# Up-projection of the second perceptron: high and low half of x in one 512 column matmul, partial sums kept in one bank, parts added on GpSimd

## The diff under test

The quarter products of a pair come in another order. The two halves of x are taken side by side as one moving operand of 512 columns: with the high weights it gives HI·HI in one half of a bank and HI·LO in the other, and a matmul of 256 columns adds LO·HI to the latter. Products that share a partial sum are accumulated in one bank, and ScalarE copies the bank out each time the sum is one that is needed. VectorE adds whole banks to those copies, and GpSimd adds the two halves of each result. Between the products TensorE takes the down-projection of an odd slice, from two pairs back, in blocks of three matmuls; the even slice of the pair before follows behind the seven products. Hidden slices are activated and split one pair later than before, and some splits and copies of x and of the output move to other places in the engines' order.

```diff
-PRODUCTS = ((("quarter", 0, 0), ("quarter", 0, 0), 4, 0),
-            (("quarter", 0, 1), ("quarter", 1, 0), 5, 0),
-            (("sum", 3), ("quarter", 1, 1), 6, 0),
-            (("sum", 1), ("sum", 1), 7, 0),
-            (("sum", 2), ("sum", 2), 4, 1),
-            (("sum", 0), ("sum", 0), 5, 1),
-            (("quarter", 1, 1), ("sum", 3), 7, 1))
+PRODUCTS = ((("quarter", 0, 0), ("quarter", 0, 0), 4, True),
+            (("sum", 2), ("sum", 2), 6, True),
+            (("sum", 1), ("sum", 1), 4, False),
+            (("quarter", 0, 1), ("quarter", 1, 0), 5, True),
+            (("sum", 0), ("sum", 0), 4, False),
+            (("sum", 3), ("quarter", 1, 1), 4, False),
+            (("quarter", 1, 1), ("sum", 3), 6, False))
 NP = len(PRODUCTS)
-SUMS_IN_USE = (1, 2, 0, 3)
+CHAINED = 4
+ADDED = 3
+SUMS_IN_USE = (2, 1, 0, 3)
+LAST_PRODUCT_OF_SUM = (2, 3, 5, 7)
 QUARTERS_IN_USE = ((0, 0), (1, 0), (1, 1))
 QUARTER_STEPS = {2: 0, 3: 1, 4: 2}
 SUM_STEPS = {5: 0, 6: 1}
+EARLIER_BLOCKS = {2: 1, 4: 1, 5: 2}
+EARLIER_BLOCKS_AT_FIRST = {1: 3, 5: 1}
...
-        x_sums_split = sb("x_sums_split", [P, 4, 2, 2, TILE // 2], F32R)
+        x_sums_split = sb("x_sums_split", [P, 2, 2, 2, TILE // 2], F32R)
+        wide = sb("hidden_in_parts", [P, 4, 2, TILE // 2])
...
-        def product(p):
-            _, _, bank, half = PRODUCTS[p]
-            return banks[:, bank, half * HALF:(half + 1) * HALF]
+        def x_sum_split(c):
+            return x_sums_split[:, c, :, :, :] if c < 2 else x_t[:, 3 - c, :, 0:KT // 2, HALF:]
+        def parts(c):
+            return wide[:, c, :, :].rearrange("p w n -> p (w n)")
...
-                for i in range(SLICE_PAIRS - 2 if last else SLICE_PAIRS):
-                    pool.wait_ge(product_ready, NP * (pair_number(t, i) + 1))
-                    load_w_sums((i + 2) % SLICE_PAIRS, i % 2)
+                for i in range(SLICE_PAIRS):
+                    n, s = pair_number(t, i), FT * t + 2 * i
+                    if not (last and i >= SLICE_PAIRS - 2):
+                        pool.wait_ge(product_ready, NP * n + 6)
+                        load_w_sums((i + 2) % SLICE_PAIRS, i % 2)
+                    if n == 0:
+                        pool.wait_ge(w_in_lo, 2 * FT)
+                    if n == 1:
+                        late_weights_out(FT - 1)
+                    for half in range(2):
+                        if half == 0:
+                            pool.wait_ge(chained, CHAINED * (n + 1))
+                        elif n == 0:
+                            late_weights_out(FT - 2)
+                        pool.wait_ge(added, ADDED * n + (1, 3)[half])
+                        pool.wait_ge(hid_lo, s + half - 1)
+                        two = wide[:, 2 * half:2 * half + 2, :, :]
+                        nc.gpsimd.tensor_tensor(h_sums[:, half, :].rearrange("p (c n) -> p c n", c=2), two[:, :, HI, :],
+                                                two[:, :, LO, :], ALU.add).then_inc(folded, 1)
...
-            def pair_up(t, i, par):
+            def product(t, i, par, p):
                 n = pair_number(t, i)
-                if n == 0:
-                    pe.wait_ge(hid_lo, FT * TILES)
-                else:
-                    pe.wait_ge(added, NP * n)
-                if t == TILES:
-                    pe.wait_ge(w_in_hi, FT + SLICE_PAIRS + i + 1)
-                    pe.wait_ge(w_in_lo, FT + SLICE_PAIRS + i + 1)
-                if i == 0:
-                    pe.wait_ge(quarter_hi, 3 * (t - TILES + 1))
-                    pe.wait_ge(quarter_lo, 3 * (t - TILES + 1))
-                pe.wait_ge(w_sums_loaded[i % 2], DMA * (SLICE_PAIRS // 2 * (t - TILES) + i // 2 + 1))
-                for p, (of_w, of_x, _, _) in enumerate(PRODUCTS):
-                    if i == 0 and of_x[0] == "sum":
-                        pe.wait_ge(x_sum_lo, 4 * (t - TILES) + p - 2)
-                    if p == 4:
-                        pe.wait_ge(first_copied, n + 1)
-                    elif p >= 5:
-                        pe.wait_ge(added, NP * n + p - 4)
-                    for j in range(2):
-                        for w, x in ((HI, HI), (HI, LO), (LO, HI)):
-                            if of_w[0] == "sum":
-                                weights = w_sums_in(i % 2)[:, j, w, of_w[1] * P:(of_w[1] + 1) * P]
-                            else:
-                                f = i + of_w[1] * SLICE_PAIRS
-                                weights = w_in[:, 2 * of_w[2] + j, w, f * P:(f + 1) * P]
-                            if of_x[0] == "sum":
-                                moving = x_sums_split[:, of_x[1], x, j, :]
-                            else:
-                                moving = quarter(x_t[:, par, x, :, :], *of_x[1:])[:, j, :]
-                            last = nc.tensor.matmul(product(p), weights, moving, start=(j == 0 and w == HI and x == HI),
-                                                    stop=(j == 1 and w == LO))
-                    last.then_inc(product_ready, 1)
+            def down_of(t, f, phase, j, passes):
...
+            def down_block(t, f, phase, j):
+                if j == 0:
+                    wait_for_hidden(t, f, phase)
+                wait_for_acc(t, f, j)
+                signs(down_of(t, f, phase, j, passes_of(phase)), f, j)
...
+            def earlier(n):
+                if n < 2:
+                    return LAST_A, FT - 2 + n, 0
+                return TILES + (n - 2) // SLICE_PAIRS, 2 * ((n - 2) % SLICE_PAIRS) + 1, 1
             def tile_of_pairs(t, par):
                 for i in range(SLICE_PAIRS):
-                    pair_up(t, i, par)
-                    if i > 0:
-                        down(t, 2 * i - 2, 1)
-                        down(t, 2 * i - 1, 1)
-                    else:
-                        if t > TILES:
-                            down(t - 1, FT - 2, 1)
-                        down(t - 1, FT - 1, 0 if t == TILES else 1)
+                    n = pair_number(t, i)
+                    blocks = iter(range(KT))
+                    for p in range(NP):
+                        product(t, i, par, p)
+                        for _ in range((EARLIER_BLOCKS if n > 0 else EARLIER_BLOCKS_AT_FIRST).get(p + 1, 0)):
+                            down_block(*earlier(n), next(blocks))
+                    if n > 0:
+                        before = n - 1
+                        down(TILES + before // SLICE_PAIRS, 2 * (before % SLICE_PAIRS), 1)
...
+            down(END - 1, FT - 3, 1)
             down(END - 1, FT - 2, 1, lo_last=True)
             down(END - 1, FT - 1, 1)
...
+            def copy_chain(n, p, c):
+                act.wait_ge(product_ready, NP * n + p + 1)
+                if n > 0:
+                    act.wait_ge(folded, 2 * n - 1 + c // 2)
+                nc.scalar.copy(parts(c), banks[:, 4, :]).then_inc(chained, 1)
+            def relu(s):
+                half = s % 2
+                act.wait_ge(folded, s - FT * TILES + 1)
+                act.wait_ge(raw_ready, s)
+                nc.scalar.activation(h_relu[:], h_sums[:, half, :], ACT.Relu, bias=0.5, scale=0.5).then_inc(relu_done, 1)
+            def hidden_in_hi(s):
+                half = s % 2
+                act.wait_ge(raw_ready, s + 1)
+                act.wait_ge(slice_used, s - 1)
+                nc.scalar.copy(hid[:, half, HI, :], h_sums[:, half, :]).then_inc(hid_hi, 1)
             def tile_of_pairs(t, par):
-                goes_on = not (isinstance(t, int) and t == END - 1)
+                goes_on = t < END - 1
                 for i in range(SLICE_PAIRS):
                     n, s = pair_number(t, i), FT * t + 2 * i
+                    ends = goes_on and i == SLICE_PAIRS - 1
                     if n == 0:
                         late_weights_in(FT - 1)
-                        act.wait_ge(w_in_lo, 2 * FT - 1)
-                    act.wait_ge(product_ready, NP * n + 1)
-                    act.wait_ge(hid_lo, s - 1)
-                    nc.scalar.copy(h_sums[:, 0, HALF:], product(0)).then_inc(first_copied, 1)
+                    copy_chain(n, 0, 0)
+                    if n > 0:
+                        relu(s - 1)
+                        hidden_in_hi(s - 2)
+                    if ends:
+                        x_sum_in_hi(t, 0)
+                    copy_chain(n, 2, 2)
+                    if i == 1:
+                        copy_acc(t, 0)
+                    if i == 0:
+                        x_sum_in_hi(t - 1, 3)
+                    if goes_on and i in QUARTER_STEPS:
+                        quarter_in_hi(t, par, QUARTER_STEPS[i])
+                    if ends:
+                        x_sum_in_hi(t, 1)
+                    copy_chain(n, 4, 3)
+                    if ends:
+                        x_sum_in_hi(t, 2)
+                    if n > 0:
+                        hidden_in_hi(s - 1)
+                    copy_chain(n, 5, 1)
+                    if i == 1:
+                        copy_acc(t, 2)
                     if n == 0:
```

(173 more changed lines are left out.)

73 lines of the change are left out of this document (43 added, 30 removed).

## The computation

```python
attn_out = softmax(q @ k^T / 8) @ v       # (8, 8, 576, 64), in chunks of 64 tokens
x = attn_out.transpose(0, 2, 1, 3).reshape(4608, 512)

h = x @ w_in                              # first perceptron, 512 -> 2048 -> 512
x = np.maximum(h, 0.0) ** 2 @ w_out

h = x @ w_in2                             # second perceptron, same sizes
g = np.where(h >= 1, h, np.where(h <= -1, 0.0, (h + 1) ** 2 / 4))
return (g @ w_out2).astype(np.float32)
```

## Where the time went without the edit

| | before |
|---|---|
| time of the timed runs | 1608.88 us |
| span of the profiled execution | 1606.9 us |
| TensorE busy | 1596.5 us, 99%, 10590 matmuls |
| VectorE busy | 1097.7 us, 68% |
| ScalarE busy | 631.5 us, 39% |
| GpSimd busy | 250.0 us, 16% |
| chain that ended last | TensorE 98%, VectorE 1% |

### Profiler output for the unedited kernel

The page is one execution under the profiler, slowest core; times in us unless marked ns, Lnnn a source line. Parts: engine busy times, 40 slices in busy tenths (PEclk is TensorE's granted clock), DMA queues, the critical chain, the costliest instruction groups (busy, mean ns, idle before and its releaser), DMA issues.

```text
span 1606.9 us, 27732 instructions
## 1 busy us (share of the span) xinstructions
PE 1596.5 (99%) x10590; PEld 1379.4 (86%) x10590; DVE 1097.7 (68%) x2188; ACT 631.5 (39%) x1506; POOL 250.0 (16%) x322
## 2 busy tenths in 40 slices
PE   8999999999999999999999999999999999999999
PEld 6888888888888888888888999999999999999998
DVE  5778776666767766653147777777777777776765
ACT  5564444444344444443453333323232333233322
POOL 5644030120404010000441000000000000000000
PEclk9999999999999999999999999999999999999999
DMA  9534132222313121201336343534343443435341
GB/s 196 140 87 121 31 112 54 79 74 67 99 27 112 40 86 27 66 14 46 109 102 190 85 152 105 158 105 154 86 155 105 134 129 98 139 105 157 105 132 53
DMA packets 174512, 162.20 MB, mean 101 GB/s; under 512 B 117280, under 2 KB 123424, under 8 KB 172080
## 3 DMA queue, kind: packets, MB, share of 16 engines
q0 software_dynamic: 44448, 96.54, 20.0%
q1 hardware_dynamic: 127280, 63.26, 14.6%
q10 hardware_dynamic: 2656, 0.66, 0.2%
HBM read 133.17 MB, written 27.26 MB: 100 GB/s over the span
## 4 chain that ended last, share of the span: by engine, by line
PE 98%; DVE 1%; DMA 0%; issue 0%; POOL 0%; ACT 0%; ACTq 0%; DVEq 0%
PE banks L695 24%; PE banks L691 24%; PE banks L617 24%; PE banks L664 22%; PE banks L746 1%; PE banks L758 1%; DMA shared<-in_k_dram 0%; PE banks L628 0%; DVE prob_sum L1218 0%; POOL w_out_split L493 0%; ACTq L1094 0%; DVE score_max L1192 0%; DVE hidden_split L1411 0%; PE banks L734 0%; DVE hidden_relu L1397 0%
## 5 line engine op out<-in xcount | busy, mean ns | idle before, releaser
L691 PE MATMUL banks<-hidden_split,w_out_split 128*128 128x512 f32 x1728 | 417.9, 391 | 0.0
L617 PE MATMUL banks<-x_t_split,w_in_split 128*128 128x512 f32 x1716 | 409.3, 389 | 0.0
L695 PE MATMUL banks<-w_out_split,hidden_split 128*128 128x512 f32 x1728 | 405.1, 390 | 0.0
L691 PEld LDWEIGHTS banks<-hidden_split,w_out_split 128*128 128x128 f32 x1728 | 322.6, 188 | 67.8 <-issue 0.3
L617 PEld LDWEIGHTS banks<-x_t_split,w_in_split 128*128 128x128 f32 x1716 | 321.9, 188 | 66.8
L695 PEld LDWEIGHTS banks<-w_out_split,hidden_split 128*128 128x128 f32 x1728 | 319.9, 188 | 63.4
L1370 DVE TENSOR_TENSOR hidden_raw<-banks,hidden_raw 128x256 f32<-128x256 f32 x504 | 200.3, 421 | 115.6 <-PE banks L664 107.9
L1298 DVE TENSOR_TENSOR hidden_split<-banks,hidden_split 128x512 fp32r<-128x512 f32 x144 | 99.6, 692 | 209.7 <-ACT banks L996 208.7
L1078 ACT ACTIVATE hidden_relu<-hidden_raw 128x512 f32<-128x512 f32 x144 | 91.0, 632 | 379.9 <-DVE hidden_raw L1370 263.8
L991 ACT ACTIVATE banks<-banks 128x512 f32<-128x512 f32 x144 | 84.6, 588 | 375.9 <-PE banks L617 374.6
L664 PE MATMUL banks<-x_sums_split,w_in_split 128*128 128x256 f32 x1728 | 219.6, 283 | 1.2 <-ACT hidden_raw L1066 1.1
(11 more groups left out here) (95 smaller groups left out, 968.1 us busy)
## 6 DMA issues: line engine op xcount, KB each, us to landing
w_in_split<-w_in_sums_split POOLq DMA_DIRECT2D x72, 1024.0 KB, 5.5
mlp_out_t<-stage SPq DMA_DIRECT2D x9, 1024.0 KB, 3.9
v_and_probs_t<-mlp_out_t SPq DMA_DIRECT2D x9, 1024.0 KB, 9.9
shared<-in_q_dram SPq DMA_DIRECT2D x68, 128.0 KB, 3.0
shared<-in_k_dram SPq DMA_DIRECT2D x68, 128.0 KB, 3.1
v_and_probs_t<-in_v_dram SPq DMA_DIRECT2D x66, 128.0 KB, 3.1
w_in_sums_split<-stage POOLq DMA_DIRECT2D x16, 512.0 KB, 3.0
out_dram<-stage SPq DMA_DIRECT2D x8, 1024.0 KB, 7.1
```

Of the source, the lines that this page charges most:

```text
L617: last = nc.tensor.matmul(h_ps[:, bank, :], w_in[:, kt, w, cols], x_t[:, par, x, kt, :], start=(kt == 0 and w == HI and x == HI), stop=(kt ...
L691: last = nc.tensor.matmul(acc[:, j, :], w_out[:, of_w, w, cols], hid[:, half, x, :], start=first, stop=end)
L695: last = nc.tensor.matmul(acc[:, j, :], hid[:, half, w, cols], w_out[:, of_w, x, :], start=first, stop=end)
```

## Expected

TensorE was taken to bound the kernel; 0.17 us less a pair over 72 pairs gave 12.3 us, with 1 to 2 us possibly lost once. Forecast 1597 us, between 1593 and 1602.5.

## Timing with the edit

Change in run time: +2.7%.

| | before | changed kernel |
|---|---|---|
| time of the timed runs, median | 1608.91 us | 1650.87 us |
| ratio, 95% interval | | 1.0267, 1.0254 to 1.0279 |
| span of the profiled execution | 1606.9 us | 1648.2 us |
| TensorE busy, matmuls | 1596.5 us, 10590 | 1608.7 us, 9582 |
| mean granted TensorE clock | 1.000 | 0.993 |

What follows compares the result with a forecast made beforehand.

Steps and rivals of the forecast that it cites:

- the waits for the copies: Partial sums in one bank: products wait for copies, 0.59 us, covered by a product (0.70 us) and down block (0.68 us).
- The hand-over between tiles: Between tiles, together with the first pairs where late weights share GpSimd: may cost 1 to 2 us once.
- The sum of the gain: Second perceptron's up-projection: 14 wide and 14 narrow matmuls, 4.87 us instead of 5.03; 0.17 us a pair, 12.3 over 72.
- well under 10.3 us: Added work per pair stays behind TensorE: ScalarE 4.8 us, VectorE 6.2 us, GpSimd two additions of about 1.3 us each.
- The adverse case that the prediction named: In each pair one dependent product waits some 0.3 us behind other work in an engine's order: 1618 us; slower 0.05.

Runs made afterwards that it cites:

- the version with a fuller VectorE: Changed kernel with x's load ahead of the store, part additions on VectorE instead of GpSimd, and the output tile's last-quarter copy ahead of them: 1604.31 us, ratio 0.9977.

## Review

### Why the prediction was wrong

It forecast 1597 us, faster by 12, and the kernel took 1650.87 us, slower by 42. The main cause of the outcome is one wait in each of eight tiles: ScalarE's first split of the next tile's x stands in its order ahead of the copy of a partial sum that TensorE needs, and x lands after it is wanted. With the load of x issued ahead of the store, and nothing else changed, the kernel took 1612.05 us: 38.8 of the 42 us went. The traces put what these waits cost at 39.6 us. Beside them stand 2.3 us ahead of the first down-projection and 6.2 us of small steps within the tiles, against a gain of 7.0 us from the shorter pairs.

The step that failed: the waits for the copies "should be covered". The prediction counted each copy as 0.59 us after its product, with about 1.4 us of other matmuls over it. That was right for the copy alone. It didn't ask what stands in front of the copy in ScalarE's order. There a split of x waited for a transfer of 8.44 us, issued only 0.3 us before the pair's first product and wanted about 3.6 us after it. In the kernel before the same transfer took 10.9 us and had 12.7, since its split stood behind the pair's activation and its load was issued about 4 us before the pair. The change moved both ends: the last hidden slice of a tile is now multiplied in the second pair of the next, so that output copy, store and the load behind the store come later, and the split came forward among the copies. Putting only the split in front in the old kernel made that kernel 1655.56 us, which shows the position alone to be enough; splitting one pair later in the changed kernel gave 1613.11 us, which shows that the late load costs nothing where the split leaves it room. With the late load and the split at its old place the room would be about 9 us, by the sum of the two traces; no run has that.

The hand-over between tiles was allowed "1 to 2 us once". It came eight times at 3 to 8 us, 39.6 us in all. 24.3 us of it is TensorE's wait for the copy; about 12 us more is the clock, an estimate from 23.9 us at the lower level. At the hand-over at 1227 us TensorE stood for 2.85 us, and then the granted clock was at its lower level of 1.2 GHz, 0.55 and 0.60 in the means of the next two stretches of 2 us, so that twelve matmuls took 4.00 us in place of 2.89. The Trainium skill describes such a case on its page "TensorE: Matmul & The Clock Gate", section "HAM oscillation — how this bites in real kernels": waits for transfers between bursts put the clock down, and each next burst starts slow. The trace agrees in part. The clock fell at six of the eight hand-overs, and at five of these the burst started at 2.4 GHz and the fall came 1.0 to 1.6 us into it.

The sum of the gain was of the right kind, but too large. It took 120 ns for a narrow and 228 ns for a wide matmul, and a pair of 10.33 us; undisturbed pairs took 10.40 us against 10.50, a gain of 7.0 us over the kernel and not 12.3. By the starts in TensorE's timeline the seven products took 4.88 us, as forecast; of the missing 0.07 us about 0.05 are in the down-projection, 5.52 us in four pieces where it had taken 5.47 in one. What in the cutting costs this no run shows. With the early load, and every wide matmul cut in two narrow ones again, a pair took 10.53 us and the kernel 7.0 us more.

That all engines were "well under 10.3 us" a pair was true of the sums, and missed that GpSimd's additions hold VectorE up. GpSimd's addition took 1.30 us, as its rows of other additions had said. But VectorE operations with both inputs in SBUF that met it took 1.10 us or 2.65 to 3.64 in place of 0.69. On its page "SBUF — State Buffer", section "SBUF: two separate sides", the Trainium skill has VectorE and GpSimd share a pair of ports that one instruction holds for its whole length. By that rule a VectorE operation that starts during an addition of GpSimd ends a fixed piece after it, and the trace agrees: all 71 lengthened operations ended 0.55 to 0.56 us after GpSimd's additions, while copies from PSUM that ran beside them took 0.68 us. The rule also gives the ports to whichever instruction starts first. There the trace differs, and the measurement decides: one subtraction started 0.54 us ahead of two additions of GpSimd and was held until both were done, 3.64 us in all, and none of GpSimd's 142 additions took over 1.31 us. The price was about 6 us, in pairs of 10.84 us where sums of x are formed: with the load early and the additions on VectorE the kernel took 1604.31 us, against 1612.05 with them on GpSimd, and 6.2 of these 7.7 us lie in the pairs. As a main cause it fell: with the additions on VectorE and the load late it was still 1641.79 us.

The adverse case that the prediction named, a product waiting behind other work in an engine's order, was of the right kind; it was sized at 0.3 us in each pair, and was 1.3 to 4.8 us of waiting in one pair of eight, with the lower clock behind it.

### What to carry to other kernels

When an engine gets a short operation that TensorE waits for, read everything in front of it in that engine's order, and for each operation there that waits for a transfer set its issue and landing against the moment at which it is now wanted: here a transfer of 10.9 us had 12.7 us before, one of 8.4 us had 3.9 us after, and moving either end of it gave back 38 us. Delaying the last slices of a tile by a pair delays the store and all that is queued behind it, so a load that does not need the store goes ahead of it. It also landed sooner there, in 4.8 us. An idle GpSimd isn't free for additions when VectorE reads two inputs from SBUF: the version with a fuller VectorE, 7.6 us of work in 10.4 by the sum of its operations, was the fastest, 0.23% ahead of the kernel before.

### What the runs showed of the hardware

A VectorE operation that meets GpSimd's addition isn't slowed in proportion but held to its end: 2.85 us beside two additions of 1.30 us, 1.10 us beside the tail of one, 0.68 us when its source is PSUM. Between two additions in a row it did not get in, and one that had started 0.25 to 0.54 us ahead of them was held as well, once in each of five traces. GpSimd's additions kept their 1.26 to 1.32 us throughout.

How long TensorE stood still doesn't by itself tell whether its clock falls. In the changed kernel the clock fell to 1.2 GHz behind waits of 2.82 us and more and stayed at 2.4 GHz behind one of 2.80 us. With the additions on VectorE it fell behind waits of 1.86, 1.91 and 1.94 us, and stayed behind another of 1.86 and one of 2.11 us. Each fall lasted 3.4 or 6.8 us.

From the second tile on, the load of x took 4.8 to 4.9 us where no store was issued right ahead of it (the early load alone), and 8.4 to 10.4 us right behind one in the changed kernel.

A wide matmul of 512 columns took 7 to 9 ns less than two narrow ones of the same columns and weights (7.0 us over the kernel's 72 x 14 of them, and 0.13 us over the 14 of an undisturbed pair).
